# First feed-forward product in pieces of 512 columns over both sequences, channel block by channel block, with the last product behind it

### What is the reference?

```python
def _moe2_ref(x, w_in, conv_w, w_out):
    h = np.maximum(x @ w_in, 0.0)
    hp = np.concatenate([zeros(B, 1, D_ff), h, zeros(B, 1, D_ff)], axis=1)
    conv_out = np.zeros_like(h)
    for k in range(3):
        conv_out += conv_w[k][None, None, :] * hp[:, k:k + S, :]
    gate = 1.0 / (1.0 + np.exp(-conv_out))
    return (h * gate @ w_out).astype(np.float32)

x = attention(q, k, v)            # (2, 768, 512)
x = mix(x)                        # u = x + token mixing; u + relu(u @ w_ch)
out = _moe2_ref(x, w_in, conv_w, w_out)
```

### What does the change do?

The first product of both sequences together (1536 tokens) is cut into three pieces of 512 columns for each hidden block: the first 512 tokens of sequence 0, the last 256 of sequence 0 with the first 256 of sequence 1 (one matmul reads both through one strided access pattern), and the last 512 of sequence 1. There are 24 pieces of 12 matmuls, by hidden block; the first nine are reordered so that those with the last half sequence come after its mixing. Relu, taps, sigmoid and products by the gate work on units of 768 tokens, 16 in all, with relu in four parts. No token is computed twice for the neighbours. All 24 pieces run before the last product; this one then takes four output tiles block by block, and the other eight tile by tile, through all eight PSUM banks. The order of the queues of the other engines, the places in SBUF and the splitting of the output weights (blocks 2 to 7 now after the last but one piece) follow from that.

```diff
 
-        vT = [at("vT0", [P, 2, CB, S], F32R, 173), at("vT1", [P, 2, CB, S], F32R, 89)]
         winraw = at("winraw", [P, 2, F], F32, 77)
         u_raw = at("u_raw", [P, CB, HALF], F32, 200)
         win = [at("win%d" % c, [P, 2, F], F32R, 125 + 8 * c if c < 3 else 113) for c in range(CB)]
 
-        HC = HALF + 2
-        g = [at("g0", [P, 2, FB, HALF], F32R, 41), at("g1", [P, 2, FB, HALF], F32R, 149)]
-        woutraw = at("woutraw", [P, 4, C], F32, 65)
-        h_sb = at("h_sb", [P, 2, 2, HC + 2], F32, 77)
-        gf = at("gf", [P, 2, HALF], F32, 121)
-        ob = [at("ob%d" % n, [P, C], F32, kb) for n, kb in enumerate((83.5, 85.5, 200))]
-        wout = at("wout", [P, 2, FB, C], F32R, 1)
+        V_STEP = 84 * KB // 4 + 512
+        v_span = at("v_span", [P, 2, V_STEP], F32R, 30)
+
+        def v_at(b, half, blk, cols):
+            first = (57, 59)[b] * KB // 4 + (half * CB + blk) * S
+            return v_span[:, 1 - b, first + cols.start:first + cols.stop]
+
+        def v_across(half, blk):
+            first = 59 * KB // 4 + (half * CB + blk) * S
+            return v_span[:, :, first:first + 256]
+
+        G_AT = (41, 53, 149, 161, 1, 13, 25, 65)
+        g = [[at("g%d%d" % (f, b), [P, 2, S], F32R, kb + 6 * b) for b in range(B)] for f, kb in enumerate(G_AT)]
+        gf = [[at("gf%d%d" % (f, b), [P, S], F32, kb + 6 * b + 3) for b in range(B)] for f, kb in enumerate(G_AT)]
+        h_sb = [[at("h_sb%d%d" % (n, b), [P, S + 2], F32, kb) for b, kb in enumerate(kbs)]
+                for n, kbs in enumerate(((77, 80.03125), (83.0625, 121)))]
...
-        H_BANK = [bank[4], bank[5]]
-        GATE_BANK = [bank[6][:, 0:HALF], bank[7][:, 0:HALF]]
-        OUT_BANK = [bank[0], bank[1], bank[2], bank[3]]
+        GATE_BANK = [psum[:, 6:8, 0:HALF], psum[:, 2:4, 0:HALF]]
+        OUT_BANK = [bank[n] for n in (0, 4, 5, 1, 6, 7, 2, 3)]
...
-        NH = NC * FB
+
+        PIECES = [(0, 0), (0, 1), (1, 0), (1, 1), (2, 0), (2, 1), (0, 2), (1, 2), (2, 2)]
+        PIECES += [(f, part) for f in range(3, FB) for part in range(3)]
+        UNITS = [(0, 0), (1, 0), (2, 0), (0, 1), (1, 1), (3, 0), (2, 1), (3, 1)]
+        UNITS += [(f, b) for f in range(4, FB) for b in range(B)]
+        RELUS = [(0, 0), (0, 1), (0, 2), (1, 0), (1, 1), (1, 2), (2, 0), (2, 1), (0, 3), (1, 3), (2, 2), (2, 3)]
+        RELUS += [(f, part) for f in range(3, FB) for part in range(4)]
+        NW = len(UNITS)
+        WOUT_EARLY = (9, 10)
+
+        def h_bank(m):
+            return bank[(4, 5, 4, 5, 0, 1, 4, 5, 0)[m] if m < 9 else (4, 5, 1, 0)[(m - 9) % 4]]
+
+        def emptied(f, part):
+            return RELUS.index((f, (0, 2, 3)[part])) + 1
...
-                if f >= 4:
-                    sp.wait_ge(wout_ready, f - 3)
-                sp.dma_start(woutraw[:, f % 4, :], w_out[f * P:(f + 1) * P, :]).then_inc(woutraw_in[f % 4], 16)
+                if f >= 3:
+                    sp.wait_ge(wout_ready, f - 2)
+                sp.dma_start(woutraw[f % 3][:], w_out[f * P:(f + 1) * P, :]).then_inc(woutraw_in[f % 3], 16)
...
-                if f == CB:
-                    pool.wait_ge(mix_ready, NC * CB)
-                pool.tensor_tensor(wout[:, 1, f], woutraw[:, f % 4, :], wout[:, 0, f].bitcast(F32), ALU.subtract)\
+                pool.tensor_tensor(wout[f][:, 1], woutraw[f % 3][:], wout[f][:, 0].bitcast(F32), ALU.subtract)\
                     .then_inc(wout_ready, 1)
 
-            def low_g(n):
-                c, f = divmod(n, FB)
-                pool.wait_ge(g_hi, n + 1)
-                pool.tensor_tensor(g[c % 2][:, 1, f, :], gf[:, n % 2, :], g[c % 2][:, 0, f, :].bitcast(F32),
+            def low_g(w):
+                f, b = UNITS[w]
+                pool.wait_ge(g_hi, w + 1)
+                pool.tensor_tensor(g[f][b][:, 1], gf[f][b][:], g[f][b][:, 0].bitcast(F32),
                                    ALU.subtract).then_inc(g_lo, 1)
 
             for c in range(CB):
                 low_w_in(c)
-            low_g(0)
-            low_g(1)
-            low_g(2)
-            low_g(3)
-            low_w_out(0)
-            low_w_out(1)
-            for f in range(2, FB):
-                low_g(f + 2)
-                low_w_out(f)
-            for n in range(FB + 2, NH):
-                low_g(n)
+            for w in range(NW - 3):
+                low_g(w)
+                if w in WOUT_EARLY:
+                    low_w_out(WOUT_EARLY.index(w))
+            low_w_out(2)
+            low_w_out(3)
+            low_g(NW - 3)
+            low_w_out(4)
+            low_g(NW - 2)
+            low_w_out(5)
+            low_w_out(6)
+            low_w_out(7)
+            low_g(NW - 1)
...
-            def hidden(n):
-                c, f = divmod(n, FB)
-                b, half = divmod(c, 2)
+            def hidden(m):
+                f, part = PIECES[m]
+                dst = h_bank(m)
+                if m == 0:
+                    pe.wait_ge(win_ready, CB)
+                    pe.wait_ge(v_lo, 3 * CB)
+                if part == 2:
+                    pe.wait_ge(v_lo, 4 * CB)
+                if m in (4, 5):
+                    pe.wait_ge(u_lo, NC * CB)
+                elif m >= 2:
+                    before = max(n for n in range(m) if h_bank(n) is dst)
+                    pe.wait_ge(h_relu, emptied(*PIECES[before]))
+
+                def tokens(half, blk):
+                    if part == 0:
+                        return v_at(0, half, blk, slice(0, 512))
+                    if part == 2:
+                        return v_at(1, half, blk, slice(S - 512, S))
+                    return v_across(half, blk)
+
+                if part == 1:
+                    dst = dst.rearrange("p (b c) -> p b c", b=2)
+                product(dst, [([win[blk][:, half, f * P:(f + 1) * P] for half in range(2)],
+                               [tokens(half, blk) for half in range(2)]) for blk in range(CB)], h_ready)
+
+            def output(t, f):
+                b, i = divmod(t, NT)
+                if t == 0:
+                    pe.wait_ge(wout_ready, f + 1)
+                pe.wait_ge(g_lo, UNITS.index((f, b)) + 1)
                 if f == 0:
-                    pe.wait_ge(v_lo, (3 * CB, 4 * CB)[b])
-                if n == 0:
-                    pe.wait_ge(win_ready, CB)
-                if n >= 2:
-                    pe.wait_ge(h_relu, n - 1)
-                cols = slice(0, HC) if half == 0 else slice(S - HC, S)
-                product(H_BANK[n % 2][:, 0:HC], [([win[blk][:, part, f * P:(f + 1) * P] for part in range(2)],
-                                                  [vT[b][:, part, blk, cols] for part in range(2)])
-                                                 for blk in range(CB)], h_ready)
-
-            def output(c, f, tiles=(0, 1, 2)):
-                if c == 0:
-                    if f == 0:
-                        pe.wait_ge(u_lo, NC * CB)
-                    pe.wait_ge(wout_ready, f + 1)
-                pe.wait_ge(g_lo, FB * c + f + 1)
-                for i in tiles:
-                    t = 3 * c + i
-                    if f == 0 and 2 <= t < 4:
-                        pe.wait_ge(v_lo, NC * CB - 3 + t)
-                    if f == 0 and t >= 4:
-                        pe.wait_ge(out_copied, t - 3)
-                    for j, (hi, lo) in enumerate(((0, 0), (0, 1), (1, 0))):
-                        last = pe.matmul(OUT_BANK[t % 4][:], g[c % 2][:, hi, f, i * P:(i + 1) * P], wout[:, lo, f, :],
-                                         start=(f == 0 and j == 0), stop=(f == FB - 1 and j == 2))
-                    if f == FB - 1:
-                        last.then_inc(out_ready, 1)
+                    if t < 4:
+                        pe.wait_ge(h_relu, emptied(*PIECES[len(PIECES) - 4 + t]))
+                    elif t < 8:
+                        pe.wait_ge(g_ready, UNITS.index((FB - 1, t // 2 - 2)) + 1)
+                    else:
+                        pe.wait_ge(out_copied, t - 7)
+                for j, (hi, lo) in enumerate(((0, 0), (0, 1), (1, 0))):
+                    last = pe.matmul(OUT_BANK[t % 8][:], g[f][b][:, hi, i * P:(i + 1) * P], wout[f][:, lo, :],
+                                     start=(f == 0 and j == 0), stop=(f == FB - 1 and j == 2))
+                if f == FB - 1:
+                    last.then_inc(out_ready, 1)
...
-            for n in range(5, FB + 1):
-                hidden(n)
-            output(0, 0)
-            for n in range(FB + 1, NH):
-                hidden(n)
-                output(n // FB - 1, n % FB)
-            for i in range(3):
-                for f in range(FB - 2):
-                    output(NC - 1, f, (i,))
-            for i in range(3):
-                output(NC - 1, FB - 2, (i,))
-                output(NC - 1, FB - 1, (i,))
+            for m in range(5, len(PIECES)):
+                hidden(m)
+            for f in range(FB):
+                for t in range(4):
+                    output(t, f)
...
+            for t in range(4, TT):
```

(262 more changed lines are left out.)

### What does the profiler show before the change?

One profiled execution on the slowest core, in us unless ns is written; L12 is line 12 of the kernel. 1 busy time (PEld: TensorE's weight loads), 2 busy tenths in 40 slices (PEclk: granted clock), 3 DMA queues, 4 the chain that ended last, 5 costly groups with the idle time before them and its releaser, 6 DMA issues.

```text
span 386.8 us, 6266 instructions
## 1 busy us (share of the span) xinstructions
PE 382.0 (99%) x2214; PEld 338.4 (87%) x2214; DVE 246.9 (64%) x621; ACT 222.6 (58%) x444; POOL 154.3 (40%) x143
## 2 busy tenths in 40 slices
PE   8999999999999999999999999999999999999996
PEld 3899999998888888888898899999999998999985
DVE  5676768666887899997998744665633433433410
ACT  3786868685677784424534454757755635634531
POOL 4999999996354102200000062124762222222220
PEclk9999999999999999999999999999999999999999
DMA  6999879326000380422222430005200200200022
GB/s 190 416 412 382 307 306 339 159 79 211 0 0 3 108 308 20 163 79 60 67 47 75 151 108 0 3 0 145 74 2 0 81 2 1 81 2 0 2 81 81
DMA packets 16160, 43.98 MB, mean 114 GB/s; under 512 B 4608, under 2 KB 5376, under 8 KB 16128
## 3 DMA queue, kind: packets, MB, share of 16 engines
q1 hardware_dynamic: 16128, 43.57, 32.1%
HBM read 32.16 MB, written 11.40 MB: 113 GB/s over the span
## 4 chain that ended last, share of the span: by engine, by line
PE 98%; DVE 1%; issue 0%; ACT 0%
PE bank L559 35%; PE bank L721 19%; PE bank L778 17%; PE bank L609 9%; PE bank L592 6%; PE bank L578 5%; PE bank L701 3%; PE bank L620 1%; PE bank L734 1%; PE bank L680 1%; DVE biased L1188 0%; ACT ob L1087 0%; DVE idle L1136 0%; DVE small L1202 0%; DVE small L1197 0%
## 5 line engine op out<-in xcount | busy, mean ns | idle before, releaser
L721 PE MATMUL bank<-b_ops,a_ops 128*128 128x512 f32 x324 | 75.5, 391 | 0.0
L559 PE MATMUL bank<-vT,win 128*128 128x386 f32 x384 | 72.7, 340 | 0.0
L721 PEld LDWEIGHTS bank<-b_ops,a_ops 128*128 128x128 f32 x324 | 60.5, 188 | 12.3
L559 PEld LDWEIGHTS bank<-vT,win 128*128 128x128 f32 x384 | 68.4, 188 | 1.9
L778 PE MATMUL bank<-wout,g 128*128 128x512 f32 x288 | 69.5, 390 | 0.0
L533 POOL TENSOR_TENSOR g<-gf,g 128x384 fp32r<-128x384 f32 x32 | 32.5, 1016 | 84.1 <-ACT g L1081 84.1
L778 PEld LDWEIGHTS bank<-wout,g 128*128 128x128 f32 x288 | 53.9, 188 | 9.7
L1523 DVE SCALAR_TENSOR_TENSOR bank<-h_sb,convw,bank 128x384 f32<-128x384 f32 x32 | 19.9, 622 | 65.2 <-ACT bank L1069 65.2
L1061 ACT ACTIVATE h_sb<-bank 128x386 f32<-128x386 f32 x32 | 15.8, 493 | 52.0 <-PE bank L559 48.3
L520 POOL TENSOR_TENSOR win<-winraw,win 128x1024 fp32r<-128x1024 f32 x4 | 9.6, 2401 | 69.7 <-ACT win L993 69.7
L862 ACT ACTIVATE pT<-bank 128x512 f32<-128x512 f32 (+1 forms) x48 | 26.8, 558 | 18.2 <-PE bank L609 17.2
(11 more groups left out here) (105 smaller groups left out, 610.3 us busy)
## 6 DMA issues: line engine op xcount, KB each, us to landing
qk_sb<-qk_laid SPq DMA_DIRECT2D x7, 792.0 KB, 10.6
w_raw<-w_tok_laid SPq DMA_DIRECT2D x6, 768.0 KB, 10.8
a_kept<-stage SPq DMA_DIRECT2D x6, 768.0 KB, 5.5
a_ops<-a_kept SPq DMA_DIRECT2D x6, 768.0 KB, 5.4
v_sb<-v_laid SPq DMA_DIRECT2D x5, 780.0 KB, 7.5
a_kept<-stage SPq DMA_DIRECT2D x9, 384.0 KB, 3.7
a_ops<-a_kept SPq DMA_DIRECT2D x9, 384.0 KB, 3.1
out<-ob SPq DMA_DIRECT2D x12, 256.0 KB, 2.1
```

Of the source, the lines that this page charges most:

```text
L559: last = pe.matmul(dst, w[a], m[b], start=(i == 0 and j == 0), stop=(i == n - 1 and j == 2))
L721: last = pe.matmul(y_bank(s)[:], a_ops[:, slot, hi, blk, :], b_ops[:, side, blk, lo, :], start=(blk == 0 and j == 0), stop=(blk == NT - 1 ...
```

### How long did it take before?

| | before |
|---|---|
| time, median of 3 | 388.47 us (388.39 to 388.53) |
| the profiled execution: time, span | 388.51 us, 386.8 us |
| TensorE matmul busy | 382.0 us, 99% of the span |
| TensorE weight load busy | 338.4 us, 87% |
| VectorE busy | 246.9 us, 64% |
| ScalarE busy | 222.6 us, 58% |
| GpSimd busy | 154.3 us, 40% |
| mean granted TensorE clock | 0.999 |
| TensorE's share of the chain that ended last | 98% |

### What was predicted before the run?

TensorE was taken to bound the kernel without gaps. The first product going from 67.5 to 66.0 us, the last keeping its matmuls, gave 1.6 us less: 386.9 us, within 386.0 to 388.4.

### What happened to the run time?

Run time went down by 0.76%.

The changed kernel takes 385.45 us (385.31 to 385.79, 6 runs) against 388.49 us (388.39 to 388.73, 6 runs). The ratio is 0.9924, with a 95% interval of 0.9913 to 0.9935: 0.76% faster, 3.0 us instead of the 1.6 us forecast. The profiled execution, at 385.79 us the longest of the six, has a span of 384.1 us, at a granted clock of 1.00.

The account below looks back on a forecast made before the run.

Parts of the forecast that it names:

- the 1.6 us forecast: On TensorE, the path that sets the end: 1.6 us less in sum, if TensorE still never waits; chance of faster 0.78.
- what bounds, and that it stays so: TensorE bounds the kernel where the change acts, its runs without a gap; no lasting wait expected after, short ones some tenths.
- The side engines: ScalarE per hidden block: some 7.0 us, with tap, sigmoid and rounding about 0.9, 0.76, 0.83 us; fits 8.25 us of TensorE.
- The way to a slower kernel: ScalarE operations on 768 tokens cost twice those on 384, a block over 8.2 us, TensorE waits about 3 us: 389.9 us; slower 0.10.
- the first product: On TensorE: 32 units x 2.11 = 67.5 us before, 24 pieces x 12 x 0.229 = 66.0 us after.
- The unit of 2.11 us: Price before: 12 first-product matmuls of 386 columns, 304.39 to 306.50 us, 176 ns each.
- The 229 ns: Price of a 512-column matmul, from 9 holding TensorE from 302.33 to 304.39 us, 2.06 us.
- that a matmul costs its columns and a fixed part, wherever it stands: TensorE matmuls of 512 and 386 columns: both about 15 ns above their columns at 2.4 per ns, so a fixed part.
- the last product at the same time before and after: On TensorE, the last product keeps its 288 matmuls; the forecast sum has no saving from it.

### Why the gain was 3.0 us and not 1.6 us

**Main cause of the gain.** TensorE is never short of work in either kernel, so the whole gain lies in how far apart its matmuls start. The first product went from 384 matmuls of 386 columns in 68.22 us to 288 of 512 in 65.60 us, 2.62 us; the last product, unchanged in its work, from 65.42 to 65.05 us, 0.37 us. Changed one step at a time, in this sequence: the new order with its gates on 768 tokens, 386 columns kept in all but two pieces, measured 387.88 us (0.54 us less between the first and the last matmul of the part, from 143.13 to 142.59 us); with 384 instead of 386 columns 386.63 us (another 1.27 us, to 141.32 us); with 512 columns and 96 fewer matmuls 385.45 us (another 1.15 us, to 140.17 us). These steps sum to 2.96 us; in another sequence they have other sizes, since the first two depend on each other.

Another count separates what the forecast had from what it lacked. With steady distances alone, 226.7 ns at 512 columns and an estimated 174.2 ns at 386 (the line through 384 and 512 columns), the first product would go from 66.9 to 65.3 us, 1.6 us less. That is the part for fewer matmuls and fewer columns. The other 1.4 us is time above the steady distances: in the first product it fell from 1.3 to 0.3 us, in the last from 0.37 us to nothing.

**Right: what bounds, and that it stays so.** The prediction held that TensorE has no gaps before and would have none after. The changed kernel has one run of 228 matmuls at 226.8 ns and behind it, without a gap, 288 of the last product. The side engines were sized well: ScalarE was estimated at 7.0 us per hidden block, with 0.9, 0.76 and 0.83 us for the tap, the sigmoid and the rounding on 768 tokens, and took 7.07 us, with 0.91, 0.79 and 0.85, under the 8.2 us that TensorE takes for three pieces. The way to a slower kernel, operations on 768 tokens that cost twice those on 384, didn't come: the first tap went from 0.59 to 0.91 us.

**Right in kind, mis-sized: the first product.** It was put at 67.5 us before and 66.0 us after, from 2.11 us for a unit and 229 ns for a matmul of 512 columns, both read from one stretch. Measured were 68.22 and 65.60 us. The unit of 2.11 us was one of a first half sequence; those of second halves take 2.14 us in the same trace, and those behind a transpose 2.20 us. The 229 ns were the mean of a run of nine that stands behind narrower matmuls; in a long run it is 226.8 ns. Both errors made the gain look smaller, by 0.7 and 0.4 us. That the forecast of 1.6 us equals the steady part counted above is luck: its two prices held 0.6 and 0.7 us of the time above the steady distances, nearly the same before and after, so that it cancelled.

**Wrong: that a matmul costs its columns and a fixed part, wherever it stands.** This is the step that failed. The prediction gave each some 15 ns above its columns, and left the last product at the same time before and after. At 384 and 512 columns in a long run the fixed part is 13.3 ns (173.3 ns at 384, 226.7 ns at 512, both less their columns at the granted 2.4 GHz). Two things come on top that the prediction had no term for. A matmul of 386 columns takes 176 to 179 ns on average over a unit and not the estimated 174.2, even in a run of 312 without any other width. And after a change of width the next matmuls are late: with 384 columns in the old order, nine of 512 after twelve of 384 lose 40 ns and six of the twelve after nine lose 26 ns. In the kernel before, nine of 512 behind a unit of 386 columns lose 24 ns (first halves) or 10 ns (second halves), which over its 25 such places is the 0.37 us of the last product. With the first product at 512 columns in the order of before, every distance of the alternating stretch was 225 to 228 ns although the products alternated as before, so it is the width that matters. The new kernel has one width from 263.76 us to its end. Only its first nine distances there, behind 384-column matmuls of the mixing, are 41 ns late together; all after them are 226 or 227 ns.

**Why a single step shows nothing.** Cutting the units of before to 384 columns, which leaves out the neighbour tokens, gave 388.21 us, 0.05% off and inside the noise: the first product got 0.87 us shorter and the last 0.61 us longer, since after each change of width the distances were late. Halving the number of changes between the products with 386 columns gave 388.36 us, nothing either. Reading the second halves from column 368 instead of 382 made the first product 0.54 us shorter and the last 0.46 us longer. With 384 columns and each product in one long run the kernel took 386.63 us. Whoever had tried one of them alone would have dropped the idea.

**The fixed part beside a stated one.** The Trainium skill, page "TensorE: Matmul & The Clock Gate", section "Back-to-back issue gap", gives N/2.4 + 2.5 ns for the isolated gap of warm matmuls, 215.8 ns at 512 columns and 162.5 ns at 384. For a sustained stream of weight loads and matmuls it gives about 131 ns at 512 columns. The traces here agree with neither: 226.7 and 173.3 ns for these float32r streams, each matmul with a weight load of its own. The slope per column agrees with the formula, and the fixed part is 13.3 ns. By the page's formula, as an estimate, 384 matmuls of 384 columns against 288 of 512 would be 62.4 against 62.2 us, nearly no gain; measured, in the same order, were 66.76 against 65.60 us.

**What stays open.** Why 386 columns cost more than their share, and why up to nine matmuls pass before a stream of a new width has its steady distance, no run here shows. Nor does one show which other widths behave like 386. The step from 386 columns in the order of before to the new order also moved the gates to units of 768 tokens; that this took no part was not tried by itself, but the steady 226.7 ns are the same before 320 us, where the engines that make the gates are busy, and after 340 us, where VectorE and GpSimd are idle.

### What carries over to other kernels?

Where TensorE is full, read the distance from start to start of its matmuls from a long run of one width, and again in the stretch in question, unit by unit: differences of 2 to 5 ns in 175, and of up to 9 ns in 227 behind a change of width, were nearly half of this gain. Where streams share TensorE, try one width for all of them, here 512 columns, a whole bank, and try without a width like 386, if needed by cutting the work across the batch. When two such costs may stand in for each other, change both before dropping the idea.

### What was not expected of the hardware?

- 384 and 512 columns: 173.3 and 226.7 ns from start to start in long runs; 386 columns: 176 to 179 ns, as the mean of a unit.
- After a change between 384 and 512 columns the distances are 229 to 236 ns (one of 224 or 225) for nine matmuls, or up to 185 ns for six, before they are steady. Where the products change and the width doesn't, they are steady from the first on.
- A moving operand of 2 x 256 columns from two places 86 KB apart in a partition costs as much as one of 512 in a row: 226.7 ns for pieces of both kinds in one run.
